# Attention, routing and two expert layers on one core: low parts placed ahead of the search answers, the second search opened in PSUM, first low parts on GpSimd, second weights in two transfers

**Profile.** The page is one execution under the profiler, slowest core; times in us unless marked ns, Lnnn a source line. Parts: engine busy times, 40 slices in busy tenths (PEclk is TensorE's granted clock), DMA queues, the critical chain, the costliest instruction groups (busy, mean ns, idle before and its releaser), DMA issues.

```text
span 1179.8 us, 36583 instructions
## 1 busy us (share of the span) xinstructions
PE 1074.7 (91%) x14224; PEld 979.2 (83%) x14224; DVE 844.2 (72%) x1742; ACT 516.3 (44%) x961; POOL 478.5 (41%) x478
## 2 busy tenths in 40 slices
PE   2799999999999823999999999999999999999996
PEld 1577777777777723999999999999999999899996
DVE  6789999999999868785775774774874874874221
ACT  6667777777777430313323323323323323323321
POOL 6666776666667433612402402402402502402400
PEclk9999999999999955999999999999999999999998
DMA  6234433333444353021021021021030030030000
GB/s 128 55 84 87 87 82 78 75 85 87 87 87 87 69 167 128 15 79 62 7 82 58 7 96 44 12 102 33 13 112 22 13 113 20 13 113 20 21 1 21
DMA packets 171794, 75.20 MB, mean 64 GB/s; under 512 B 148208, under 2 KB 166384, under 8 KB 171760
## 3 DMA queue, kind: packets, MB, share of 16 engines
q1 hardware_dynamic: 168688, 65.30, 21.2%
q0 software_dynamic: 3072, 9.44, 2.5%
HBM read 65.29 MB, written 9.44 MB: 63 GB/s over the span
## 4 chain that ended last, share of the span: by engine, by line
PE 54%; DVE 5%; issue 1%; POOL 0%; ACT 0%; DVEq 0%; POOLq 0%; ACTq 0%
PE tb L1905 26%; PE acc L1553 7%; PE acc L1555 6%; PE acc L1554 6%; PE tb L1553 2%; PE tb L1555 2%; PE tb L1554 2%; PE ps_r L1468 1%; DVE levels L1330 1%; DVE hid_low L1747 1%; DVE thr L1274 1%; DVE slot L1282 1%; DVE w_low L1781 1%; PE tb L1858 0%; PE tb L1859 0%
## 5 line engine op out<-in xcount | busy, mean ns | idle before, releaser
L1731 ACT CAST ab_high<-ab 128x384 fp32r<-128x384 f32 x96 | 49.3, 513 | 231.5 <-DVE ab L1814 215.7
L1814 DVE TENSOR_TENSOR ab<-tb,a_sb 128x384 f32<-128x384 f32 x96 | 53.4, 556 | 99.0 <-PE tb L1905 93.6
L1601 POOL TENSOR_TENSOR w_low<-w1s,w_high 128x384 fp32r<-128x384 f32 x62 | 62.3, 1014 | 152.0 <-ACT w_high L1679 152.0
L1526 POOL DMA_INDIRECT xg<-x_rows,tok_next x24 | 23.4, 975 | 227.8 <-issue 196.7
L1905 PE MATMUL tb<-x_high,wb_high 128*128 128x384 f32 x288 | 99.7, 346 | 0.0
L1905 PE MATMUL tb<-x_high,wa_high 128*128 128x384 f32 x288 | 97.4, 338 | 0.0
L1553 PE MATMUL acc<-wo_high,ab_high 128*128 128x384 f32 x288 | 96.9, 336 | 0.4 <-DVE ab_low L1817 0.4
L1905 PE MATMUL tb<-x_high,wa_low 128*128 128x384 f32 x288 | 97.0, 337 | 0.0
L1817 DVE TENSOR_TENSOR ab_low<-ab,ab_high 128x384 fp32r<-128x384 f32 x96 | 53.6, 558 | 60.1 <-ACT ab_high L1731 60.1
L1555 PE MATMUL acc<-wo_high,ab_low 128*128 128x384 f32 x288 | 96.5, 335 | 0.0
L1554 PE MATMUL acc<-wo_low,ab_high 128*128 128x384 f32 x288 | 96.5, 335 | 0.0
(11 more groups left out here) (304 smaller groups left out, 3084.7 us busy)
## 6 DMA issues: line engine op xcount, KB each, us to landing
w1s<-in_moe_w SPq DMA_DIRECT2D x8, 1536.0 KB, 6.4
w2s<-in_moe_w SPq DMA_DIRECT2D x8, 1536.0 KB, 10.0
a_re_in<-in_a_re SPq DMA_DIRECT2D x32, 192.0 KB, 3.1
a_im_in<-in_a_im SPq DMA_DIRECT2D x32, 192.0 KB, 3.7
qk<-in_q SPq DMA_DIRECT2D x26, 192.0 KB, 2.7
qk<-in_k SPq DMA_DIRECT2D x26, 192.0 KB, 3.2
vv<-in_v SPq DMA_DIRECT2D x48, 96.0 KB, 2.8
x_rows<-ysb SPq DMA_DIRECT2D x24, 192.0 KB
```

Of the source, the lines that this page charges most:

```text
L1601: nc.gpsimd.tensor_tensor(w1p[1][:, f % NW1, :, :], w1_tile(f), w1p[0][:, f % NW1, :, :].bitcast(F32), ALU.subtract).then_inc(s["w1_low"], 1)
L1814: nc.vector.tensor_tensor(ab[:, f % 2, :], tb[(2 * f + 1) % 4][:, 0:CAP], a_sb[:, f % 2, :], ALU.mult).then_inc(s["ab_made"], 1)
```

**Old kernel.**

- median of three runs: 1182.44 us (1181.5 to 1183.95)
- the profiled execution's own time: 1181.68 us
- its span: 1179.8 us
- PE busy over the span: 1074.7 us, 91%
- DVE, ACT, POOL busy: 844.2, 516.3, 478.5 us
- attention ends, first PE work of expert 0: about 418 us, 470.55 us

**Reference program.**

```
logits = x @ w_gate                       # 3072 x 8
for idx in argsort(-logits.flatten()):    # best scores first
    tok, e = idx // 8, idx % 8
    if tok is free and expert e has fewer than 384 tokens: assign tok to e
for e in range(8):
    out[mask_e] = relu(x[mask_e] @ w1[e]) @ w2[e]      # w1: 384x1024, w2: 1024x384
a = out @ w_a; b = out @ w_b              # 384 x 1536
result = (a * b) @ w_out                  # 1536 x 384
```

**Modification.** The number of instructions hardly changes. What changes is their order, the engine of two, the memory of some tiles, and when a transfer is issued.

- DVE: route_vector has one more yield, between the levels and lows/thr. The low part hid_low of tiles 3 and 5 now stands ahead of a search's answer where it stood behind it, and the three x_low stand ahead of lows and thr of search 3 where they stood behind. The second routing's opening ahead of expert 0 (route_start for 1) works on a copy of the scores in the PSUM tile acc[1], made by ACT during attention's last work or soon after, and on acc[0], instead of SBUF tiles.
- POOL: after the first gather it makes the low parts of the first two w1 tiles (from DVE). The three w_a/w_b pieces that stood there come later, behind w2 tiles 1, 3 and 5 of the first expert (MID_AFTER).
- SP: w2 of each expert is loaded as two transfers, tiles 0 and 1, then 2 to 7, with a semaphore each. For the first expert both wait until the first third of the gathered tokens has landed.
- PE: 13 instead of 16 warm-up matmuls.

```diff
-WARM_UP = 16
+WARM_UP = 13
-MID_LOWS = 3
+MID_AFTER = (1, 3, 5)
-PIECES_AFTER = (1, 1, 2, 2, 3, 1, 1, 0)
+PIECES_AFTER = (2, 1, 2, 2, 3, 1, 1, 0)
...
     def route_start(...)      # scores, masked, same may now be PSUM views
+        if best_again is not None:
+            v.tensor_copy(best_again, best[:])
...
                 step(ins)
+            yield n[1]
             step(v.tensor_scalar(lows[:, i + 1:i + 2], level, steps[:, i:i + 1], lows[:, i:i + 1],
...
         if first:
-            sp.wait_ge(tokens_sent, 1)
-        sp.dma_start(w2s[:], rows_of(w2)).then_inc(m_sem["w2_gathered"], 16)
+            sp.wait_ge(x_gathered[0], 16)
+        sp.dma_start(w2s[:, 0:2, :], rows_of(w2)[:, 0:2, :]).then_inc(m_sem["w2_gathered"], 16)
+        sp.dma_start(w2s[:, 2:FT1, :], rows_of(w2)[:, 2:FT1, :]).then_inc(m_sem["w2_rest"], 16)
...
                     w2_low(p, f)
+                    if f in between:
+                        i = EARLY_LOWS + between.index(f)
+                        piece_low(i, homes[i])
...
             gather_tokens(pool, 0)
-            pool.sem_inc(tokens_sent, 1)
-            for i in range(EARLY_LOWS, EARLY_LOWS + MID_LOWS):
-                piece_low(i, homes[i])
-            pool.wait_ge(s["w1_low"], after("w1_low", 0, 2))
-            pool.sem_inc(pool_pass, 1)
-            split_weights(0, 2)
+            split_weights(0, MID_AFTER)
...
+            nc.scalar.copy(acc[1][:, 0:E * G].rearrange("p (e g) -> p e g", e=E), lg).then_inc(scores_copied, 1)
...
-            for _ in route_start(dve, 1):
+            dve.wait_ge(scores_copied, 1)
+            for _ in route_start(dve, 1, scores=in_bank(acc[1], 0), masked=in_bank(acc[0], 0), same=in_bank(acc[0], 1),
+                                 best_again=acc[1][:, E * G:E * G + G]):
                 pass
-            for f in range(2):
-                dve.wait_ge(s["w1_high"], after("w1_high", 0, f + 1))
-                nc.vector.tensor_tensor(w1p[1][:, f, :, :], w1_tile(f), w1p[0][:, f, :, :].bitcast(F32), ALU.subtract
-                                        ).then_inc(s["w1_low"], 1)
             split_x_low(dve, 0)
...
                 hidden_low(p, 2)
-                next(pieces, None)
-                next(pieces, None)
+                pieces_of_round(1)
                 hidden_low(p, 3)
-                next(pieces, None)
+                pieces_of_round(3)
```

More of the change, by code:

```diff
@@ L1275, in thresholds, with compare @@
                                ALU.mult, ALU.add)
-    def compare(v, i, half, alone):
+    def compare(v, i, half, alone, scores_of=best[:]):
         gs = HALVES[half]
-        scores = best[:, gs].unsqueeze(2).broadcast_to([P, G // 2, NTH])
+        scores = scores_of[:, gs].unsqueeze(2).broadcast_to([P, G // 2, NTH])
         thresholds_of = thr[:, min(i, 1), :].unsqueeze(1).broadcast_to([P, G // 2, NTH])
@@ L1608, in w2_low, with split_weights @@
                                         ALU.subtract).then_inc(s["w2_low"], 1)
-            def split_weights(p, first=0):
-                for f in range(first, 2):
+            def split_weights(p, between=()):
+                for f in range(2):
                     w1_low(p, f)
@@ L1665, in _ @@
             pool.wait_ge(m_sem["y_scattered"], E * moved["y_scattered"])
-            for n in ("w1_gathered", "w2_gathered"):
+            for n in ("w1_gathered", "w2_gathered", "w2_rest"):
                 pool.wait_ge(m_sem[n], E * moved[n])
```

45 lines of the change are left out of this document (26 added, 19 removed).

**After the run.** Faster: a run takes 1.2% less time than it did.

| | before | after |
|---|---|---|
| median | 1183.2 us, 4 runs (1181.5 to 1184.42) | 1168.78 us, 4 runs (1167.64 to 1171.36) |
| ratio after / before | | 0.9882, 95% interval 0.986 to 0.9904 |
| profiled execution, own time and span | 1181.68, 1179.8 us | 1171.36, 1169.6 us |
| routing's first row on DVE starts at | 419.3 us | 421.72 us |
| from there to the end of the span | 760.50 us | 747.88 us |

The kernel is 1.2% faster; 1171.5 was forecast, with a range of 1168.3 to 1176. The moment at which attention ends moves from execution to execution, between 416.74 and 422.65 us over the fourteen profiles of this study, though the attention is the same in all (some kernels have one more ACT copy at its end, of 0.32 us). So I compare kernels from the first routing's first row (extremes on DVE) to the end: 760.50 - 747.88 = 12.6 us.

What follows compares the result with a forecast made beforehand. PE was taken to bound the kernel from expert 0 on, and a routing and gather chain before it. 8.7 + 3.0 - 1.3 - 0.7 + 0.7 = 10.4 us off 1181.68 gave 1171.3, stated as 1171.5, range 1168.3 to 1176.

Steps and rivals of the forecast that it cites:

- Steady experts: Experts 1 to 6: hid_low ahead saves 5.9 us, x_low ahead 3.4, less 0.6 of new stall; 8.7 us gained.
- The late ask: Experts 1 to 6: the later answer and compares cost PE 0.1 us of new stall per expert, -0.6 us together.
- First product: Ahead of the first expert: with w2 later the gathers land after 3.0 us, so PE's first product comes 3.0 us earlier.
- Clock: At the first product: the rise to full speed stays in place, 3.0 us run at half speed; -1.3 us.
- x_low and search 4: First expert: no x_low gain, since search 4's compare hangs on POOL's late pieces and w2 tile 7; 0.
- The pieces: First expert: POOL's second and third inserted pieces delay answers of searches 1 and 2; -0.7 us, between 0 and 1.8 lost.
- PSUM opening: Second routing's opening, ahead of expert 0: same instruction sizes and no earlier gather; 0, with 2.2 us as the other end.
- The gather starts earlier: Rival, ahead of the first product: the PSUM opening brings the gather forward, 1.2 to 2.2 us more, about 1169.8; chance 0.28.
- POOL keeps DVE out over a run: Rival, first expert: inserted pieces hold DVE until POOL next idles, 3.5 us for one hold, 1175; chance 0.13.
- The asks come late in every expert: Rival, six experts: the second compare or search 2's loses what hid_low won, leaving 3.4 + 1 us, 1176.5; chance 0.08.
- no change: Rival, whole kernel: the waits moved are replaced by equal ones; chance 0.02.
- Slower than before: Rival, first expert: POOL holds DVE at all three pieces, each on PE's path, 1187; chance 0.04.

Runs made afterwards that it cites:

- order alone: Kernel before with only DVE's order changed: low parts of tiles 3 and 5 and the x_low ahead of the answers; ratio to before 0.9878.
- w2 behind the last third: Changed kernel with w2 issued when the last third of the gathered tokens has landed, not the first; single run, 1167.70 us.
- hid_low only: Kernel before with the low parts of tiles 3 and 5 ahead of the answers, x_low left behind; single run, 1178.32 us.
- x_low only: Kernel before with x_low ahead of lows and thr of search 3, tiles 3 and 5 left behind their answers; single run, 1181.41 us.
- POOL edit only: Kernel before with the first two w1 low parts on POOL and the three pieces among the first expert's tiles; ratio to before 1.0.
- pieces on DVE: Changed kernel with the three mid pieces made by DVE ahead of x_high instead of by POOL in the first expert; ratio to before 0.9885.
- opening in SBUF: Changed kernel with the second routing's opening back in its SBUF tiles; ratio to before 0.9892.
- front alone: Changed kernel with DVE's order in the experts put back to that of before; ratio to before 0.9986.
- early transfer: Changed kernel with an extra indirect gather nobody uses on POOL, some 13 us ahead of the first real one; ratio to before 0.9854.
- early transfer with pieces on DVE: Changed kernel with both the extra early indirect gather and the three mid pieces made by DVE; ratio to before 0.9805, 1166.72 us.
- w2 later only: Kernel before with only w2 changed: two transfers, waiting for the first gathered third; ratio to before 0.9998.
- kernel with DVE idle: Changed kernel with DVE waiting from tok_next until the first third of the tokens has landed; single run, 1174.82 us.

**Why the forecast held.**

**Steady experts: forecast 8.7, measured 9.9, and 10.4 with the order alone.** The mechanism was right in each part. Before, six middle experts were 6 x 87.5 + 1.7 for the two long stalls. Removed were 6 x 0.83 + 1.7 = 6.7 for hid_low (I had 5.9) and 6 x 0.60 = 3.6 for x_low (I had 3.4). Two terms were mis-sized. The short stall costs 0.42 us and not 0.35: I had taken the difference of two starts, and PE lost a little more behind it than that. The late ask, priced at -0.6, did not occur: no middle expert has a wait left. 8.7 + 0.8 + 0.2 + 0.6 is 10.3, where the order alone shows 10.4. The changed kernel's middle experts take 86.13 us against 86.07; that 0.06 each, 0.4 in all, I leave open, within what profiles differ by.

**First product: forecast 3.0, measured 1.97.** The step that failed is "the other two gathers are alone and land after 3.0 us". w2 waits for the first third only, and the third third was issued at 465.76, before w2 at 466.39, but not landed; it took 4.2 us. With w2 behind the last third the three land 3.0 to 4.1 us after issue, the third after 3.1 us, and the term is 3.02, the size forecast.

**Clock: forecast -1.3, measured -0.1.** PE is granted 0.50 of full speed at the first product as before; it lasts 2.4 us from there where it was 2.2, so 0.2 x 0.44. I had let the rise stay at its place while the work moved ahead of it; here it moved with the work. In other kernels it did not. How long half speed lasted behind the first product, summed over windows of one microsecond:

| kernel | half speed, us |
|---|---|
| hid_low only, before, x_low only, after, w2 behind the last third | 2.1, 2.2, 2.2, 2.4, 2.5 |
| POOL edit only, pieces on DVE, opening in SBUF | 3.5, 3.9, 4.2 |
| front alone, early transfer, early transfer with pieces on DVE | 4.9, 5.1, 5.1 |
| order alone, w2 later only | 5.6, 7.6 |

(In the kernel with DVE idle it was 8.5, with PE idle for 2.6 of them.) Between the ends of the table lie 5.5 us, worth 2.4 us of time, more than most single edits of the front. Each is one profile, and neither the first product's place nor the length of the wait ahead of it puts them in order; what sets it stays open. It does explain why the order-alone kernel's first expert, 89.42, is not shorter still: 90.33 less the 0.8 and 1.4 below is 88.1, and 5.6 - 2.2 = 3.4 us more at half speed take 1.5 us back.

**First expert otherwise: forecast 0.0, measured +0.8.** Three terms. Its own two stalls, forecast 0.7: 0.8, the steady figure. x_low and search 4, forecast 0 ("its x_low gain is lost", "hangs on w2 tile 7, not on DVE's order"): +1.4, and this step was wrong. That POOL's late pieces hold the compare was right. But which of the two starts first is decided by DVE's order, and the x_low-only kernel, which leaves POOL's order alone, cuts the wait to 0.44. The pieces, forecast -0.7 between 0 and -1.8: -1.4 to -1.6, of which 1.33 stand as idle in the two stalls. The place was right, thr held behind the first piece; the second piece, which I took for half of one, cost as much as the first. 90.33 - 0.8 - 1.4 + 1.4 + 0.1 gives the 89.64 within 0.1. That this stretch came out 0.8 from its forecast and not further is luck: a gain of 1.4 that I had ruled out and a cost twice the one that I had priced partly cancel.

**PSUM opening: forecast 0, and worth 0 against the kernel before; 0.4 us at the first product against the same kernel with the opening in SBUF.** The gather did not start earlier for it. What it takes away is the hold on the third row, which I had ruled out by the 0.95 us of the earlier trace rows. That row had begun 0.05 us ahead of the compare, so it could not show what a compare that comes first does.

**The rivals.** *The gather starts earlier* through the opening: it did not (3.51 against 3.54 us), and an idle DVE does not bring it forward either (3.46).

The Trainium skill (SBUF — State Buffer, section "Who interferes with whom") infers that descriptor generation is not stalled by a DVE instruction with two SBUF inputs. These runs do not agree: where such a compare had begun ahead of the third row and still had 0.7 us to run, in four kernels, the row took 1.50 to 1.51 us, and beside compares that read PSUM 0.95. At the start of the gather nothing speaks against it: with DVE idle the 3.5 us stay. The 3.4 against 1.0 that spoke for this rival was the price of being first.

*POOL keeps DVE out over a run*: it did not in the changed kernel. POOL's tiles and pieces stand back to back from 475.07 to 493.07, and DVE's longest row in that stretch is 1.70 us. But the semaphore steps that I named as the reason are not it: the tiles of w1 have them, and the DVE piece at 461.26 above was held over two of those (3.20 us instead of 0.95), as was a 0.35 us instruction of the kernel with DVE idle (2.52 us). In all seven kernels where a DVE row was held over more than one of POOL's subtractions it had begun during the gather's third row; why that matters is open.

*The asks come late in every expert* and *no change*: a middle expert has PE busy for 86.10 of 86.10 us and is 1.4 us shorter than before. *Slower than before* needed three holds of 3.5 us or more, and the first and second cost 0.66 and 0.67.

The sum, 10.4, was 2.2 below the 12.6 measured: +1.2 steady, -1.0 first product, +1.2 clock, +0.8 the rest of the first expert. The errors had both signs, so that the sum is closer than its terms is in part luck: the first product's -1.0 and the clock's +1.2 cancel. The range held them. The median stood 2.7 us under the forecast; the profiled execution, 1171.36, was the slowest of the four.

**What to carry to other kernels.**

On an engine that serves a saturated one, put the result that the bound engine needs next ahead of work whose result it needs later: here that alone was 11 of 12.6 us, and it also removed stalls whose length depended on chance. When a bulk load is held back for small transfers, let it wait for the last of them to land, not the first (one run of one kernel shows it here, by 1.0 us at the first product). Issue a first indirect transfer early, while GpSimd waits anyway, if the program's first real one is on the path.

**What was not expected of the hardware.**

- The first indirect transfer of the program started 3.3 to 3.7 us after the instruction that made its index had ended, and the first of each later gather 1.0 to 1.1 us after; its row took 1.17 us (1.24 to 1.32 in three kernels) and theirs 0.95. A dummy transfer ahead of it takes the cost over.
- A descriptor row of POOL took 1.50 to 1.51 us instead of 0.95 where a DVE instruction with two SBUF inputs had begun ahead of it and still had 0.7 us to run, and 0.95 beside the same instruction with one input in PSUM.
- A 0.31 us DVE instruction on a 128x64 tile was stretched to 1.15 and 1.54 us and ended within 0.1 us of a POOL subtraction that ran beside it. It was held even where it had begun 0.03 to 0.10 us ahead of the subtraction, and free from 0.10 us on. Which experts had the long stall differed from kernel to kernel: two of the middle ones in the kernel before, none with w2 later only.
- A DVE subtraction that takes 0.55 us alone was held for 5.80 to 6.23 us over three POOL subtractions, and others for 2.52 and 3.20 us over two; each had begun during the gather's last descriptor row. Beside a run of thirteen POOL subtractions in the changed kernel no DVE row took longer than 1.70 us.
- After the same wait for the gather, PE stayed at 1.2 GHz for 2.1 to 7.6 us of nearly unbroken work, and the kernel's order near it did not tell which.
